# Two expert tiles of the most chosen expert, routed from the first twelve token tiles and placed ahead of the final routing

**Profile.** One profiled execution on the slowest core, in us unless ns is written; L12 is line 12 of the kernel. 1 busy time (PEld: TensorE's weight loads), 2 busy tenths in 40 slices (PEclk: granted clock), 3 DMA queues, 4 the chain that ended last, 5 costly groups with the idle time before them and its releaser, 6 DMA issues.

```text
span 650.4 us, 14904 instructions
## 1 busy us (share of the span) xinstructions
PE 613.2 (94%) x4468; PEld 509.6 (78%) x4469; DVE 417.6 (64%) x1148; ACT 307.6 (47%) x678; POOL 168.3 (26%) x241
## 2 busy tenths in 40 slices
PE   7999999999999999999999169999999999999995
PEld 6888888888788888889897057878888888888883
DVE  3777779466987888778798869484362272263521
ACT  4767779487147426506446006473261252162611
POOL 4554556400000000000000017455252243153240
PEclk9999999999999999999999669999999999999998
DMA  8978883020300010010043434587072173163000
GB/s 334 338 258 280 294 281 115 2 81 1 114 17 1 23 42 0 16 50 0 17 163 145 192 114 161 181 297 265 34 254 81 32 253 96 32 209 131 11 27 3
DMA packets 31636, 80.41 MB, mean 124 GB/s; under 512 B 4330, under 2 KB 7146, under 8 KB 31600
## 3 DMA queue, kind: packets, MB, share of 16 engines
q1 hardware_dynamic: 25520, 65.81, 29.3%
q0 software_dynamic: 3200, 8.92, 4.1%
q10 hardware_dynamic: 2880, 5.24, 2.4%
HBM read 71.83 MB, written 9.70 MB: 125 GB/s over the span
## 4 chain that ended last, share of the span: by engine, by line
PE 87%; DVE 8%; ACT 2%; issue 2%; POOL 1%; ACTq 0%; DVEq 0%; POOLq 0%
PE banks L754 22%; PE banks L756 22%; PE banks L755 22%; PE banks L630 3%; PE banks L886 3%; PE banks L697 2%; PE banks L706 2%; DVE banks L1090 2%; PE banks L660 2%; PE banks L644 1%; PE banks L855 1%; PE banks L674 1%; PE banks L670 1%; PE banks L841 1%; PE banks L721 1%
## 5 line engine op out<-in xcount | busy, mean ns | idle before, releaser
L1090 DVE CUSTOM_DVE_ANT_0 banks<-x,xT 128x512 f32<-128x512 f32 x136 | 91.2, 717 | 0.6 <-DMA xT<-in_w 0.4
L1360 DVE TENSOR_SCALAR hid<-banks 128x512 f32<-128x512 f32 x40 | 27.6, 691 | 89.6 <-PE banks L756 88.1
L1387 ACT ACTIVATE prob<-neg,negmax 128x160 f32<-128x160 f32 (+1 forms) x136 | 59.1, 436 | 29.4 <-DVE negmax L945 19.7
L754 PE MATMUL banks<-we_hi,hid_hi 128*128 x160 | 67.0, 419 | 1.8 <-DVE hid_lo L1365 1.8
L754 PE MATMUL banks<-we_hi,xg_hi 128*128 x160 | 65.1, 407 | 0.6 <-DVE xg_lo L1341 0.6
L1490 ACT ACTIVATE k_sum<-banks 128x512 f32<-128x512 f32 (+2 forms) x40 | 21.4, 534 | 92.0 <-PE banks L756 87.5
L756 PE MATMUL banks<-we_hi,xg_lo 128*128 x160 | 63.2, 395 | 0.0
L755 PE MATMUL banks<-we_lo,xg_hi 128*128 x160 | 63.2, 395 | 0.0
L756 PE MATMUL banks<-we_hi,hid_lo 128*128 x160 | 63.2, 395 | 0.0
L755 PE MATMUL banks<-we_lo,hid_hi 128*128 x160 | 63.2, 395 | 0.0
L554 POOL MEMSET xg<- 128x1024 f32 x1 | 1.0, 952 | 233.7 <-PE banks L756 233.7
(11 more groups left out here) (223 smaller groups left out, 1408.8 us busy)
## 6 DMA issues: line engine op xcount, KB each, us to landing
we_raw<-in_w_e SPq DMA_DIRECT2D x56, 512.0 KB, 4.7
qk<-in_qk_t SPq DMA_DIRECT2D x32, 448.0 KB, 6.1
vw<-in_v_t SPq DMA_DIRECT2D x32, 256.0 KB, 4.8
w_raw<-in_w_mix ACTq DMA_DIRECT2D x20, 256.0 KB, 4.0
x_rows<-x SPq DMA_DIRECT2D x17, 256.0 KB, 2.0
xT<-in_w SPq DMA_DIRECT2D x8, 256.0 KB, 3.3
xT<-in_w_e SPq DMA_DIRECT2D x4, 512.0 KB, 5.2
first_raw_end<-in_w_e SPq DMA_DIRECT2D x4, 512.0 KB, 5.0
```

The lines of the kernel that those rows point to most:

```text
L754: pe.matmul(dst, left[0], right[0], start=first, stop=False)
L1090: dve.tensor_tensor_reduce(product[:, k % 2, :], x2[:, t, :], w9(e), 1.0, 0.0, ALU.mult, ALU.add, dot[:, t % 2, e:e + 1]).then_inc(dotted, 1)
L1360: dve.tensor_scalar(hid[:, D * h:D * (h + 1)], ps_h[:, h, :], 0.0, None, ALU.max).then_inc(hid_ready, 1)
L1387: act.activation(prob[:, t % 2, c], neg[:, c], ACT.Exp, scale=-1.0, bias=negmax[:, t % 2, k:k + 1], accum_out=rsum[:, t % 2, k:k + 1]).the ...
```

**Timings so far.**

- time, median of 3: 652.88 us
- the profiled execution: its time: 652.11 us
- the profiled execution: its span: 650.4 us
- TensorE matmul busy: 613.2 us (94%)
- VectorE busy: 417.6 us (64%)
- ScalarE busy: 307.6 us (47%)
- GpSimd busy: 168.3 us (26%)
- granted TensorE clock, mean: 0.977

**Computes.**

```python
xk = mu_k * x + (1 - mu_k) * x_prev; xr = mu_r * x + (1 - mu_r) * x_prev
k = np.maximum(xk @ w_k, 0.0)                      # 512 -> 1024
x = sigmoid(xr @ w_r) * ((k * k) @ w_v)
logits = x @ w_gate                                # 8 experts
local_gate = sigmoid(x @ w_local)
for b in range(B):
    for s in range(S):
        fresh_e = argmax(logits[b, s])
        e = fresh_e if s == 0 or local_gate[b, s] < 0.5 else prev_e
        prev_e = e
        p = softmax(logits[b, s])
        out[b, s] = p[e] * (np.maximum(x[b, s] @ w1[e], 0) @ w2[e])
```

**Modification.** Inside the mix, the last but one group also carries an early routing: the logits of the first 12 token tiles (NA = 12) are used to find each of their tokens' experts, the expert most of them chose (`most_chosen`), and the first 256 of its tokens, which fill two expert tiles (EARLY = 2). These tokens are marked `taken`. The weights of that expert are loaded first, by its number read from SBUF. The two tiles are gathered from the x2 rows stored by then, and are multiplied right behind the mix; the final routing runs in between, on the tokens that are left, with tables from tile 2 on. All eight experts follow in their order, so nine sets of weights are loaded in place of eight, and each of the eight experts keeps at least one tile. The logits of the last two token tiles come from TensorE (`turn_x2`, `logits`) in place of VectorE's dot products. The relu of the two early tiles' hidden rows moves to ScalarE, and so do the unscaled copies of their outputs, which are scaled and scattered when the gates are there. The clock-keeping transposes behind the routing are 4 in place of 36 and 4.

```diff
+EARLY = 2
+MT = EARLY + (TOK + (P - 1) * E) // P
+NA = FULL * GT
...
             sp.wait_ge(mix_added, 2 * DC * GROUPS)
+            sp.wait_ge(first_known, 1)
+            first = sp.value_load(first_i[0:1, 0:1], min_val=0, max_val=E - 1)
             for j in range(PARTS):
...
+                load_part(bass.ds((PARTS * first + j) * P, P), j)
...
@@ tensor, inside mix_group
+                    if last_group(g) and f == FC - 3:
+                        find_early_slots()
...
+                    if group_before_last(g) and t == 1:
+                        turn_keeps(early)
...
+                        if group_before_last(g) and (t, f) == (0, 2):
+                            turn_last_runs(early)
+                        if group_before_last(g) and (t, f) == (1, 0):
+                            turn_carries(early)
+                        if group_before_last(g) and (t, f) == (1, 3):
+                            turn_chosen(early)
+                        if group_before_last(g) and (t, f) == (1, 6):
+                            count_picks(early)
+                        if last_group(g) and (t, f) == (1, 1):
+                            turn_x2(0)
+                        if last_group(g) and (t, f) == (1, 2):
+                            turn_rows(0, 0)
+                        if last_group(g) and (t, f) == (1, 4):
+                            logits(0)
...
@@ tensor, behind the mix
-            keep_clock(IDLE_TURNS)
...
+            first = slice(0, 1)
+            pe.wait_ge(k_copied, FC * GROUPS + 2)
+            pe.wait_ge(we_lo_ready, PARTS // 2 + VPARTS)
+            pe.wait_ge(xg_lo_ready, 2)
+            hidden(0, first, 0, range(0, 2))
+            turn_x2(1)
+            hidden(0, first, 0, range(2, DC)).then_inc(hid_summed, 1)
+            hidden(0, first, 1, range(0, 1))
+            logits(1)
+            hidden(0, first, 1, range(1, 2))
+            pe.wait_ge(r_ready, NT + 2)
+            turn_hidden(0, 0)
+            hidden(0, first, 1, range(2, DC)).then_inc(hid_summed, 1)
+            turn_keeps(final)
+            turn_rows(1, 1)
+            pe.wait_ge(we_lo_ready, VPARTS + VPARTS)
+            outputs(0, 0, first, range(0, 1))
+            turn_hidden(0, 1)
+            outputs(0, 0, first, range(1, 2))
+            turn_last_runs(final)
+            outputs(0, 0, first, range(2, 4))
+            turn_carries(final)
+            outputs(0, 0, first, range(4, 5))
+            turn_chosen(final)
+            outputs(0, 0, first, range(5, 7))
+            count_picks(final)
+            outputs(0, 0, first, range(7, FC)).then_inc(y_summed, 1)
+            pe.wait_ge(xg_lo_ready, 3)
+            pe.wait_ge(hid_ready, 3)
+            hidden(1, first, 0, range(DC)).then_inc(hid_summed, 1)
+            pe.wait_ge(hid_ready, 4)
+            hidden(1, first, 1, range(DC // 2))
+            turn_hidden(1, 0)
+            hidden(1, first, 1, range(DC // 2, DC)).then_inc(hid_summed, 1)
+            pe.wait_ge(y_copied, 1)
+            outputs(1, 0, first, range(0, 1))
+            turn_hidden(1, 1)
+            outputs(1, 0, first, range(1, 6))
+            find_slots()
+            outputs(1, 0, first, range(6, FC)).then_inc(y_summed, 1)
+            sum_gates()
...
+            turn_rows(EARLY, 0)
             keep_clock(IDLE_TURNS // 8)
+            with pe.Fori(1, MT // 2) as k:
...
@@ vector, inside mix_group of the last but one group
+                        choices(early)
...
+                        early_picks()
...
+                    elif group_before_last(g) and t == 1:
+                        most_chosen()
...
+                        early_onehots()
...
@@ vector, behind the mix
+            rest_of_rows(0)
+            keep_logits(0)
+            last_x2(1)
...
+            keep_logits(1)
             dve.wait_ge(logit_ready, NT)
+            fresh_choice(final)
+            dve.tensor_tensor(ldiff[:], logit[:, :, 0:E], by_token(lmax[:], E), ALU.subtract).then_inc(diff_ready, 1)
+            rest_of_hidden(0, 0)
+            runs(final)
+            rest_of_hidden(0, 1)
+            carries(final)
+            rest_of_rows(1)
+            choices(final)
...
+            for t in range(2):
+                dve.wait_ge(x2_stored[t], 16 * GROUPS)
+            rest_of_part(1, slice(1, 2), 0)
...
+            slot_onehots(0, NT // 2)
+            rest_of_hidden(1, 0)
+            slot_onehots(NT // 2, NT)
```

More of the change, by code:

```diff
@@ L130, in local_steps, with program @@
     return 2 * JT * b + JT * q + v
-def program(nc, qk_t, qg_t, v_t, v_x, v_z, mu, w_9, w_mix, w_e, out, x2_d):
+@dataclass
+class Choice:
+    tiles: int
+    number: int
+    lmax: object
+    work: object
+    fresh: object
+    keep: object
+    carry: object
+    carryT: object
+    pick: object
+    keepT: object
+    run: object
+    chosenT: object
+def program(nc, qk_t, qg_t, v_t, v_x, v_z, mu, w_9, w_9t, w_mix, w_e, out, x2_d):
     with ExitStack() as ctx:
@@ L207, in program @@
         w9_last = sb("w9_last", [P, D], to=mix)
+        product = sb("product", [P, 2, D], to=mix)
+        k2_hi = sb("k2_hi", [P, FC, GT * P], F32R, to=mix)
+        k2_lo = sb("k2_lo", [P, FC, GT * P], F32R, to=mix)
         mix_raw = sb("mix_raw", [P, 2, GT * P], to=mix)
@@ new lines, in choice @@
+        def choice(tag, tiles, number, rows, to):
+            return Choice(tiles=tiles, number=number,
+                          lmax=sb(f"lmax{tag}", [P, tiles], to=to),
+                          work=sb(f"work{tag}", [P, tiles, E], to=to),
+                          fresh=sb(f"fresh{tag}", [P, tiles], to=to),
+                          keep=sb(f"keep{tag}", [P, 2, tiles], to=to),
+                          carry=sb(f"carry{tag}", [1, 3, tiles + 1], to=to),
+                          carryT=sb(f"carryT{tag}", [tiles, 1], to=to),
+                          pick=sb(f"pick{tag}", [P, E, tiles], BF16, to=to), **rows)
@@ new lines, in program @@
+        raw_end = sb("raw_end", [P, PARTS // 2, 2 * D])
+        routing = ExitStack()
+        sb("below_routing", [P, (EXP_CHUNKS + EXP_CHUNKS // 4) * D], to=routing)
+        turned_rows = ExitStack()
+        rows = token_rows("", NT, turned_rows)
+        turned_rows.close()
+        by_gate = sb("by_gate", [P, NT, 3, LATER], BF16, to=routing)
+        sb("rest_of_rows", [P, (5 * P - NT * 3 * LATER // 2)], to=routing)
+        final = choice("", NT, 1, rows, routing)
+        ldiff = sb("ldiff", [P, NT, E], to=routing)
@@ new lines, in program @@
+        upto_gt = sb("upto_gt", [P, E, NT], to=routing)
+        by_tile = sb("by_tile", [P, NT, 3, LATER], BF16, to=routing)
+        by_slot = sb("by_slot", [P, NT, P], BF16, to=routing)
+        slot_of = sb("slot_of", [P, 3, LATER], to=routing)
+        ended = sb("ended", [1, LATER, E], to=routing)
+        tile_e = sb("tile_e", [1, 3, LATER + 1], to=routing)
+        routing.close()
+        piece = ExitStack()
+        sb("below_by_slot_early", [P, (4 * EXP_CHUNKS - 7) * D // 2], to=piece)
@@ L251, in program @@
[L251 to L263, removed]
@@ L556, in _ @@
             pool.wait_ge(slots_ready, 1)
[L560 to L574, removed]
+            for t in range(GT):
+                pool.wait_ge(x2_stored[t], 16 * FULL)
+            for b in range(EARLY):
+                gather(b, b, NA * P)
+            last_parts(0, slice(0, 1))
+            pool.wait_ge(slots_ready, 2)
+            for t in range(GT):
+                pool.wait_ge(x2_stored[t], 16 * sum(t < n for n in SIZES))
+            for b in range(EARLY):
+                pool.wait_ge(xg_turned, b + 1)
+                gather(EARLY + b, b, TOK)
+            pool.wait_ge(gates_summed, 1)
+            last_parts(1, slice(1, 2))
+            for b in range(EARLY):
+                scatter(b, b)
             pool.wait_ge(tables_ready, 1)
-            tiles = pool.value_load(table[0:1, 2 * MT:2 * MT + 1], min_val=E, max_val=MT)
-            with pool.Fori(0, MT // 2) as k:
+            tiles = pool.value_load(table[0:1, 2 * MT:2 * MT + 1], min_val=EARLY + E, max_val=MT)
+            with pool.Fori(1, MT // 2) as k:
                 for b in range(2):
@@ L773, in _, with turn_keeps, turn_last_runs @@
             keys_part(0, GT, 1)
+            ps_chain, ps_chain_odd = banks[:, 6, :], banks[:, 7, :]
+            def turn_keeps(ch):
+                pe.wait_ge(fresh_ready, ch.number + 1)
+                for k in range(2):
+                    mm = pe.transpose(ps_chain[0:ch.tiles, P * k:P * (k + 1)], ch.keep[:, k, :], ident[:])
+                mm.then_inc(route_pe, 1)
+            def turn_last_runs(ch):
+                n = ch.tiles
+                pe.wait_ge(runs_ready, ch.number + 1)
+                for k in range(2):
+                    mm = pe.transpose(ps_chain_odd[0:1, n * k:n * (k + 1)], ch.run[:, k, P - 1:P], ident[0:n, 0:n])
+                mm.then_inc(route_pe, 1)
@@ new lines, in turn_carries, with turn_chosen, count_picks @@
+            def turn_carries(ch):
```

(80 more changed lines are left out.)

714 lines of the change are left out of this document (423 added, 291 removed).

**Outcome.** The kernel now needs 1.6% less time.

The kernel after the change takes 641.86 us (median of 4 runs, 641.48 to 642.73) against 652.86 us; the ratio is 0.9836, 95% interval 0.9819 to 0.9853. The profiled execution took 641.48 us with a span of 639.5 us.

A forecast was written before the change was run, and what follows sets the result against it. TensorE was taken as the bound after the VectorE-set hole: first expert matmul 365.5, early tiles to 395.7, wait to 402.7, eighteen tiles to 637.8, plus 2.5 us: 640.5 us, range 633 to 651 with 8 chances in 10.

The forecast's parts named there:

- the hole that the change fills: Between mix and expert tiles, 358.48 to 389.25: 30.8 us without expert matmuls on TensorE, set by VectorE; two early tiles fill it.
- The start of the first expert tile: Behind the mix: first expert matmul near 365.5 us, where it was 389.25 before.
- 4 us of new TensorE work: Ahead of the first expert matmul: early turns, counts, slot search, transposes of x2 and rows, about 4 us exposed.
- 3 us of lateness of VectorE: Around the mix's end: VectorE, busy 48 of 59 us, gets some forty small early steps but loses eighteen dot products; 3 us.
- The two early tiles: Behind the mix: 26.1 us for two tiles and 4 us of routing matmuls between them, ending at 395.7.
- The wait ahead of the third tile: After the early tiles: slots, tables, gather, rounded weights; 9.8 us before, 2 to 3 us covered, so 7 us, to 402.7.
- The eighteen remaining tiles: From 402.7 on: eighteen tiles at 13.06 us each, ending at 637.8.
- From span to time: After the last tile: 2.5 us between span and time, giving 640.5 us.
- the risk of a 21st tile: Chosen expert under 256 early tokens: 21st tile, 13.1 us, and VectorE lagging 4 us more, 657.6 us; slower had chance 0.12.

The follow-up runs named there:

- the kernel with all edits: Kernel after without VectorE's wait for GpSimd's row numbers, with the five early turns later in the mix, and 8 and 12 idle transposes around the gate sums: 634.41 us.

**Why the prediction was right, and what it had wrong.**

The forecast was 640.5 us, the measured time 641.86 us. Point by point:

- The main cause of the gain, before costs, is what was forecast: two expert tiles of 12.3 us run while the final routing is computed. With the same early tiles but the routing put ahead of them the kernel took 655.7 us, so the overlap is worth 13.9 us. The forecast rightly named the hole that the change fills: no expert matmul between the end of the mix, which it put at 358.48 us, and 389.25 us. But all that comes with the early tiles costs 10.9 us again, so 3.0 us of the measured 11 are theirs.
- The start of the first expert tile was forecast for 365.5 us: 358.48, and 4 us of new TensorE work, and 3 us of lateness of VectorE. It was 365.11 us, but by two errors that nearly cancel. 358.48 is the start of VectorE's last product; TensorE's own last matmul of the mix started at 356.63, so the hole was 1.6 us longer than counted. And that matmul moved by 8.25 us, not 7: TensorE waited 3.5 us for VectorE (1.8, 0.8, 0.7 and 0.2), and the rest, 4.8 us, is the added turns and small matmuls.
- The two early tiles were forecast to take 30.1 us (26.1 us and 4 us of routing matmuls) and to end at 395.7 us. They took 28.6 us: the last of their matmuls started at 393.32 us and ended at 393.7. The step was 1.5 us too large, since an undisturbed tile takes 12.3 us and not the 13.06 us that was taken as a mean with waits in it.
- The wait ahead of the third tile was put at 7 us; it was 13.2 us (393.7 to 406.92). This is the term that was mis-sized. The forecast took over the chain from the slot search to the first expert matmul as it had been, 9.8 us, with 2 to 3 us of it covered. The covered part was right (2.2 us). The chain was longer: from the start of the slot search's matmuls to the turning of the tile's rows it took 7.2 us before (379.72 to 386.94) and 7.7 us after (391.54 to 399.22), but from there to the first expert matmul 2.3 us before and 7.7 us after. In the last part xg_lo, the low part of the rows, waited on VectorE behind two subtractions for the next weights, which took 6.68 us instead of 2.35 us beside GpSimd's of the same kind. With GpSimd's subtractions put behind its scatters, VectorE's pair took 2.35 us and the third tile started 4.0 us earlier, but the time fell by 0.6 us only, because the collision then came one step later, inside the third tile. The trace of before held the warning: at 402.8 us one such subtraction took 3.4 us beside GpSimd's.
- VectorE also sat 2.5 us waiting for GpSimd to copy row numbers before it made the gates' one-hots. It did so in the kernel before too, so this belonged to the 9.8 us and isn't what was mis-sized, but it could be removed: without this wait the kernel took 636.1 us, 5.8 us less, since VectorE's subtractions then also came ahead of GpSimd's.
- Behind the wait, the third tile's first matmuls came 0.43 us apart in place of 0.23, at a granted clock of 0.50, after TensorE had idled. In the kernel with all edits they came 0.23 us apart and the tile was no shorter (14.8 us to its output copy, 14.5 without that), because it then waited for VectorE inside. So no gain from the clock is shown in this tile.
- The eighteen remaining tiles were put at 13.06 us each, 235 us; they took 639.5 - 406.92 = 232.6 us. That this term came out too large, and so hid part of the mis-sized wait, has a cause that the forecast didn't have at all: the change moved the operands in SBUF. In the kernel before, the rows' and hidden tiles start 64 bytes past the residue of 256 bytes that the weights have, in the kernel after at the same residue, and a tile takes 12.32 us in place of 12.54 us. An unused tile of 192 bytes in the kernel before, and nothing else, gave 647.7 us, 5.0 us faster; 64 unused bytes in the kernel after gave 647.3 us, 5.5 us slower. Most of that is the matmuls' pace; 1.2 us is one wait for VectorE's hid_lo, in the middle of one tile, which the kernels with the distance have and those without it don't.
- From span to time the forecast added 2.5 us, the median time less the span of one faster execution. Within that execution it is 652.11 - 650.4 = 1.7 us, and 2.0 us after.
- The logits of the last two token tiles by TensorE were counted only as less work for VectorE and a little more for TensorE. Alone in the kernel before they gave 649.2 us, 3.6 us, because the routing chain starts with the last logits.

So of the 11 us, 7.8 come from two side parts, as measured together in the kernel before (644.8 us; where tiles lie in SBUF gave 5.0 us alone, and the logits 3.6 us alone), and 3.0 us net come from the early tiles on top of them. The split goes by that order; what the logits' move is worth in the kernel after, where the final routing is hidden, was not run. The forecast gave the whole gain to the early tiles. That its total came within 1.4 us of the measured time is therefore in good part luck: the wait was 6 us too short, the tiles were 1.5 and 2.4 us too long, and the placement, worth 5 us, had no term. What the risk of a 21st tile would have cost was not met: the page counts 20 tiles.

The Trainium skill, page "SBUF — State Buffer", section "Who interferes with whom", says that a VectorE instruction with two SBUF inputs contends with a GpSimd instruction that reads SBUF. The trace agrees: both subtractions read two SBUF operands, and VectorE's pair took 6.68 us beside GpSimd's and 2.35 us apart. The same page, section "Operand start alignment", gives legal start addresses and says that its runs timed nothing; here 64 unused bytes in the kernel after cost 5.5 us.

What stays open: why the distance between the residues of the moving and the stationary operand matters. Distances of 0, 64 and 128 bytes were run, all start addresses were multiples of 32 bytes, and no smaller step was tried. With the early routing's turns put later, the waits in the mix fell from 3.3 to 2.0 us and the time by 0.4 us only. The matmuls behind the one wait left came 0.43 us apart for 3.4 us, which by the rows is enough to lose the gain, but no run held the clock up there. And open is why the version with all three edits (634.4 us) is 1.6 us faster than the one without the wait for the row numbers alone (636.1 us), when their traces differ by 0.3 us.

**What to carry to other kernels.**

Filling a hole moves the chain that made it behind the filler: price what comes first after the filler (here gates, a gather, the next weights) as a chain of its own, engine by engine, before counting the hole as gained. When a change adds or removes tiles in SBUF, compare the pace of a steady stretch that the change doesn't touch; if it moved, put an unused tile into the old kernel and time that alone, or the main idea is credited with it. Subtractions of large SBUF tiles on VectorE and GpSimd should not stand at the same time where VectorE's is waited for. And judge a removed wait by the end of the tile behind it, not by its start: here the third tile once started 4.0 us earlier and ended no earlier.

**What the runs showed of the hardware that was not expected.**

- Matmuls of 512 float32 columns in three passes ran 0.233 us apart when the stationary and the moving operand started 64 or 128 bytes apart modulo 256, and 0.227 to 0.229 us when they started at the same residue: 12.54 and 12.32 us an undisturbed tile. The kernels took 652.7 and 647.7 us; 1.2 us of that difference is a wait for VectorE.
- A VectorE subtraction of 128x1024 float32 from SBUF took 1.2 us alone and 3.3 us on average beside GpSimd's of the same size. In the kernel after, each of VectorE's two ended 1.1 us after one of GpSimd's (402.72 and 406.02, against 401.64 and 404.93).
- A granted clock of 0.50 and matmuls 0.43 us apart came behind a wait of 1.9 us ahead of the third tile, though 30 idle transposes had run ahead of that wait, and behind one wait of 2.0 us in the middle of the busy mix. With waits of at most 1.2 us ahead of the third tile, in the kernel with all edits, the clock stayed at 1.00. In the mix of the kernel after, with waits of 1.8, 0.8 and 0.7 us, it was 1.00 too.
